# Attention products between two turns of row tiles, and the feed-forward work dealt out anew

### What does this kernel compute?

```python
for t in range(S):
    cur = einsum('bhd,bhe->bhde', u * k[t], v[t])
    y[t] = einsum('bhd,bhde->bhe', r[t], state + cur)
    state = w[t][..., None] * state + einsum('bhd,bhe->bhde', k[t], v[t])
x = y.transpose(0, 2, 1, 3).reshape(3072, 384)
x = ((x @ w1) * (x @ w2) @ w3) @ w_out
h = x @ w_in
out = (h * clip(h + 3, 0, 6) / 6) @ w_out2
```

### Which lines change?

The full-row products of `pe_y` no longer stand at its head but between the two turns. Both turns are now in slot 5, and no feed-forward work stands between them; the work of slots 5 and 6 follows behind the second turn. The shares of the nine slots are dealt out anew, their sum being 24.8 in both versions of `FF1_WEIGHT`. The flag that starts an accumulation moves from the full-row products to the row tiles of the first turn. In rounds 0 and 1 the shares stay, and those of slots 5 and 6 stand behind the second turn.

```diff
--- before.py
+++ after.py
@@ -47,8 +47,8 @@
 FOLD_BEHIND = ((2, 2, 2, 2, 1, 2, 2, 3, 3), (4, 4, 2, 2, 1, 2, 2, 3, 3))
 FOLD_LATE = FOLD_EARLY + sum(sum(x) for x in FOLD_BEHIND)
 
-FF1_WEIGHT = (2.9, 3.4, 3.1, 3.3, 2.3, 2.6, 0.8, 2.6, 3.8)
-FF1_FIRST = (2.9, 3.4, 3.1, 3.3, 2.3, 1.4, 0.8, 3.0, 4.6)
+FF1_WEIGHT = (3.4, 4.0, 3.2, 3.5, 2.9, 1.2, 0.6, 2.4, 3.6)
+FF1_FIRST = (3.1, 3.6, 3.1, 3.4, 2.6, 1.0, 0.6, 3.0, 4.4)
 
 
 def tile_work(m):
@@ -334,38 +334,42 @@
         last.then_inc(pe_S, 1)
 
 
-    def pe_y(pe, n, g, turn):
+
+
+    def pe_y(pe, n, g):
 
         dst = (PT[:, :], HB[:, 0, :])
         sources = [(1, mid[:])] + ([(0, state[:, g])] if n >= NG else [])
-        for bb in range(GB if turn == 0 else 0):
+        for turn in range(2):
+            if turn:
+                pe.wait_ge(pe_turn, n + 1)
             for half, source in sources:
-                for p in range(PAIRS):
-                    q, at = bb * PAIRS + p, 2 * T + half * HALF
-                    nc.tensor.matmul(dst[bb][p * HD:(p + 1) * HD, at:at + HALF], source[:, q, HD:2 * HD],
-                                     X[n % 2][:, 0, q, half * HALF:(half + 1) * HALF],
-                                     start=(half == 1), stop=False, skip_group_check=True)
-
-        for half, source in sources:
-            for bb in range(GB):
-                o = (bb + turn) % 2
-                rows = slice(*HEAD[o])
-                for p in range(PAIRS):
-                    q, at = bb * PAIRS + p, o * T + half * HALF
-                    nc.tensor.matmul(dst[bb][p * HD:(p + 1) * HD, at:at + HALF], source[rows, q, 0:HD],
-                                     X[n % 2][rows, 0, q, half * HALF:(half + 1) * HALF],
-                                     start=False, stop=False, skip_group_check=True)
-        for o in range(2):
-            for plane in range(2):
                 for bb in range(GB):
-                    half = (bb + turn) % 2
-                    rows = slice(*ROWS[half])
+                    o = (bb + turn) % 2
+                    rows = slice(*HEAD[o])
                     for p in range(PAIRS):
-                        q, at = bb * PAIRS + p, (2 if plane else o) * T + half * HALF
-                        last = nc.tensor.matmul(dst[bb][p * HD:(p + 1) * HD, at:at + HALF],
-                                                nv[rows, plane, bb, 2 * p + o, :], AS[rows, o * Q + q, :],
-                                                start=False, stop=True, skip_group_check=True)
-        last.then_inc(pe_Y if turn else pe_turn, 1)
+                        q, at = bb * PAIRS + p, o * T + half * HALF
+                        nc.tensor.matmul(dst[bb][p * HD:(p + 1) * HD, at:at + HALF], source[rows, q, 0:HD],
+                                         X[n % 2][rows, 0, q, half * HALF:(half + 1) * HALF],
+                                         start=(turn == 0 and half == 1), stop=False, skip_group_check=True)
+            for o in range(2):
+                for plane in range(2):
+                    for bb in range(GB):
+                        half = (bb + turn) % 2
+                        rows = slice(*ROWS[half])
+                        for p in range(PAIRS):
+                            q, at = bb * PAIRS + p, (2 if plane else o) * T + half * HALF
+                            last = nc.tensor.matmul(dst[bb][p * HD:(p + 1) * HD, at:at + HALF],
+                                                    nv[rows, plane, bb, 2 * p + o, :], AS[rows, o * Q + q, :],
+                                                    start=False, stop=True, skip_group_check=True)
+            last.then_inc(pe_Y if turn else pe_turn, 1)
+            for half, source in sources if turn == 0 else []:
+                for bb in range(GB):
+                    for p in range(PAIRS):
+                        q, at = bb * PAIRS + p, 2 * T + half * HALF
+                        nc.tensor.matmul(dst[bb][p * HD:(p + 1) * HD, at:at + HALF], source[:, q, HD:2 * HD],
+                                         X[n % 2][:, 0, q, half * HALF:(half + 1) * HALF],
+                                         start=False, stop=False, skip_group_check=True)
 
     def pe_x_rest(pe, n, g, par):
 
@@ -400,10 +404,7 @@
         elif slot == 5:
             pe.wait_ge(*((act_mid, n + 1) if n < NG else (dve_mid, n + 1 - NG)))
             pe.wait_ge(dve_dg, n + 1)
-            pe_y(pe, n, g, 0)
-        elif slot == 6:
-            pe.wait_ge(pe_turn, n + 1)
-            pe_y(pe, n, g, 1)
+            pe_y(pe, n, g)
         elif slot == 8 and n < EARLY:
             pe_x_rest(pe, n, g, n // NG % 2)
 
```

### What did one profiled run look like?

How to read it: one execution, slowest core, us unless ns; L and a number is a source line. 1 busy time by engine, 2 the same in 40 slices (tenths; PEclk the granted TensorE clock), 3 DMA queues, 4 the chain that set the end, 5 groups by cost and what they waited for, 6 DMA issues and landing times.

```text
span 856.5 us, 19091 instructions
## 1 busy us (share of the span) xinstructions
PE 841.8 (98%) x8235; PEld 671.4 (78%) x8235; DVE 498.1 (58%) x633; ACT 343.3 (40%) x678; POOL 111.5 (13%) x86
## 2 busy tenths in 40 slices
PE   8989999999999999999999999999999999999998
PEld 5655778777777777787888888888888888888886
DVE  6687779888888888882254533433433433433332
ACT  2456353452552543552344433323333323333322
POOL 1111314323323323321000000000000000000000
PEclk9899999999999999999999999999999999999999
DMA  9754134043153252202102001001000000000001
GB/s 326 282 141 118 40 80 115 7 117 82 41 118 70 52 119 62 59 26 112 76 1 110 1 1 38 0 1 38 1 1 37 1 1 37 0 0 36 0 0 38
DMA packets 12270, 51.02 MB, mean 60 GB/s; under 512 B 1856, under 2 KB 1984, under 8 KB 10464
## 3 DMA queue, kind: packets, MB, share of 16 engines
q1 hardware_dynamic: 11904, 48.83, 19.7%
q10 hardware_dynamic: 288, 1.05, 0.3%
HBM read 45.16 MB, written 4.72 MB: 58 GB/s over the span
## 4 chain that ended last, share of the span: by engine, by line
PE 84%; DVE 11%; issue 2%; DMA 1%; ACT 1%; DVEq 0%; ACTq 0%
PE bank L948 23%; PE bank L734 19%; PE bank L970 11%; PE bank L747 9%; PE HB L970 8%; DVE X L538 5%; PE PT L970 4%; PE HB L310 2%; PE bank L821 2%; PE HB L331 2%; DVE T L542 1%; DVE XR L622 1%; DMA X<-in_rkT 1%; PE HB L320 1%; PE PT L365 1%
## 5 line engine op out<-in xcount | busy, mean ns | idle before, releaser
L1151 DVE SCALAR_TENSOR_TENSOR graw<-gt,bank 128x512 f32<-128x512 f32 x95 | 65.3, 688 | 169.3 <-ACT gt L1058 169.3
L1058 ACT ACTIVATE gt<-bank 128x512 f32<-128x512 f32 x95 | 56.8, 598 | 179.3 <-PE bank L948 179.3
L734 PE MATMUL bank<-xh,w12h 128*128 128x512 f32 x288 | 114.8, 399 | 0.3 <-DVE ab L774 0.3
L734 PE MATMUL bank<-xh,w12l 128*128 128x512 f32 x288 | 114.3, 397 | 0.0
L734 PE MATMUL bank<-xl,w12h 128*128 128x512 f32 x288 | 113.8, 395 | 0.0
L948 PE MATMUL bank<-zh,wih 128*128 128x512 f32 x288 | 112.0, 389 | 0.0
L948 PE MATMUL bank<-zl,wih 128*128 128x512 f32 x288 | 112.0, 389 | 0.0
L948 PE MATMUL bank<-zh,wil 128*128 128x512 f32 x288 | 112.0, 389 | 0.0
L1153 DVE TENSOR_TENSOR gl<-graw,gh 128x512 fp32r<-128x512 f32 x95 | 65.8, 692 | 66.4 <-ACT gh L1062 66.4
L1062 ACT ACTIVATE gh<-graw 128x512 fp32r<-128x512 f32 x95 | 60.0, 632 | 72.0 <-DVE graw L1151 72.0
L538 DVE TENSOR_TENSOR X<-X,T 128x1024 f32<-128x1024 f32 x60 | 83.7, 1394 | 3.2 <-ACT XR L432 0.9
(11 more groups left out here) (139 smaller groups left out, 1477.8 us busy)
## 6 DMA issues: line engine op xcount, KB each, us to landing
nrk<-in_rk SPq DMA_DIRECT2D x11, 768.0 KB, 7.5
X<-in_rkT SPq DMA_DIRECT2D x20, 384.0 KB, 7.0
nv<-in_vp SPq DMA_DIRECT2D x12, 512.0 KB, 3.7
out_y<-osb SPq DMA_DIRECT2D x18, 256.0 KB, 2.1
W<-in_wT SPq DMA_DIRECT2D x22, 192.0 KB, 3.6
w<-in_w3T SPq DMA_DIRECT2D x8, 512.0 KB, 9.3
w12raw<-in_w SPq DMA_DIRECT2D x3, 1024.0 KB, 14.1
wiraw<-in_w_in SPq DMA_DIRECT2D x1, 3072.0 KB, 10.2
```

The source lines that it names most:

```text
L734: last = nc.tensor.matmul((pa if kind == "a" else pb)[:, :], lhs, (xh, xl, xh)[part][par][:, kk, :], start=(i == 0), stop=(i == UP // 2 - 1))
L1058: nc.scalar.activation(gt[:], hb[f % 2][:, :], ACT.Relu, bias=3.0).then_inc(act_t, 1)
L1151: nc.vector.scalar_tensor_tensor(graw[:], gt[:], 6.0, hb[f % 2][:, :], ALU.min, ALU.mult).then_inc(dve_g, 1)
```

### How long did it take before?

| | us |
|---|---|
| median of 3 runs | 860.49 (859.8 to 860.61) |
| profiled execution | 858.23 |
| its span in the trace | 856.5 |
| TensorE matmul busy (PE) | 841.8 (98%) |
| VectorE busy (DVE) | 498.1 (58%) |
| ScalarE busy (ACT) | 343.3 (40%) |

### What did the forecast say?

TensorE was taken to set the end, so time moves by its boundaries and waits: 3.0 us saved on boundaries and 1.0 on waits, 4.0 us faster in sum, giving 856.5 us, range 853.5 to 860.2.

### Did it help?

Slower: a run takes 1.6% more time than it did.

The changed kernel takes 872.1 us (median of four runs, 869.36 to 873.86) against 860.14 us before, a ratio of 1.0161 (95% interval 1.0136 to 1.0187). It is slower by about 12 us; the forecast was 4 us faster, with at most 860.2 us.

A forecast was written before the change was run, and what follows sets the result against it.

The forecast's parts named there:

- y taken as its matmuls plus boundaries: TensorE's y in each round: matmuls unchanged in number and size, so time moves only by what boundaries and waits cost.
- the wait for the first turn: Before the second turn of y on TensorE: should be hidden behind the full-row products put between the turns.
- The boundaries saved: One pair of small-large steps on TensorE goes, 0.35 us, against 0.1 more around full-row products: net 0.25 times 12 rounds.
- The wait of the second block products for VectorE's XR: Their weight load waits 2.5 us in total; 1.7 us more filling per round after y removes most, counted as 1.0 us.
- less filling before y: Before y in each round 1.7 us less filling stands, where VectorE waited for TensorE; no cost was counted.
- The way to the other side: Copies of moved a and b tiles queue on ScalarE and VectorE: 0.5 us in ten rounds, 862.5 us; slower given 0.10.

### Why was the prediction wrong?

The changed kernel took 872.1 us where 856.5 was forecast, 1.6% slower (ratio 1.0161, interval 1.0136 to 1.0187) and not 0.5% faster. The forecast counted 3.0 us for boundaries between small and large products that the change saves, and 1.0 us for a wait that it fills. Two of its steps failed in what they left out.

*The main cause.* The change put two limits in the rounds that were not there before, and a round takes the longer of the two. TensorE's own work is still 32.5 us a round; where its instructions run out in y it is 33.8 to 34.4 us. On VectorE's side a round takes 33.8 to 33.9 us, because two multiplications of the feed-forward block moved ahead of the round's own work in its queue. Before the change a round took 32.8 us on average. Seven rounds in the middle took 229.4 us before and 238.6 after. With only five products moved back to other slots, which frees VectorE's queue, they took 235.7 us, with only a pause of five large products in y 236.3, with both 229.1, and the kernel 858.4 us, the time of before (ratio 1.0005, 0.9988 to 1.0022). Either limit alone keeps most of the loss.

*First failed step: y taken as its matmuls plus boundaries.* The forecast put the full-row products between the two turns, let them hide the wait for the first turn, and counted nothing else. The wait was hidden: from the full-row products to the second turn it is about 0.1 us beyond their own pace. But the large products between the turns had done more than separate them: they were 3 us in which the next instructions could arrive. Without them y is 224 matmuls in 2.8 us, and in eight of twelve rounds TensorE stood still for 1.3 to 1.9 us after 140 to 211 of them (rounds 0 and 1, whose y takes no earlier state, have 176 in all). Adding 128 instructions far ahead of the rounds moved the gaps to other rounds, adding 256 left them at the same matmul; so they hang on the place in the instruction stream, in pieces of 256. The Trainium skill (Runtime: NRT & Kernel Launch, Instruction fetch mechanics) states that instruction memory is refilled in 16 KiB blocks of 256 instructions. The trace agrees, with 61 packets for 1.00 MB, one packet more for 256 added instructions, and gaps that repeat after 256.

*The boundaries saved: 0.25 us in each of 12 rounds, 3.0 us.* The mechanism was right, the size too large: in rounds without a gap TensorE's own work was 32.47 us (33.88 less a wait of 1.41) against 32.57 in a round of before without a wait, 0.1 us. Over 12 rounds that is about 1.2 us, an estimate.

*The wait of the second block products for VectorE's XR: most of it was to go, 1.0 us.* It did go. It came back as a wait of the first block products, 1.41 us in each of the two later rounds whose y had no gap.

*Second failed step: less filling before y, where VectorE waited for TensorE rather than the reverse, was put at no cost.* It counted products and did not ask in which slot a feed-forward tile ends. With the new shares two of the four `b` products end one slot earlier, and VectorE takes its work in order. In round 7 it stood 2.87 us for ScalarE's copy of `a` (which ScalarE takes after sixteen diagonals and a square) with the round's diagonal behind it, and 1.10 us for TensorE with the pair products behind it. So it reached the result of y 4.1 us after that was written, and TensorE stood 1.41 us. About 1.0 us of that is one 128x128 product that took 1.38 us instead of 0.35 beside GpSimd, whose own work the moved `ab` had made late. It was slow in all seven rounds of both kernels with the new slots (as changed, and with the pause alone) and in none with the old ones. The new slots are shown to be the cause; how much is the order and how much the slower work was not tried apart.

*The way to the other side* named just this queueing, at 0.5 us in each of ten rounds and 862.5 us (ten such stalls on top of 856.5 make 861.5). VectorE's limit is 1.1 us above the old round, and the starved instruction stream, which was not on the list, stood beside it.

The rest of the 12.9 us between the two profiled executions lies around these rounds: 1.9 us by the second block products of round 2, 1.1 in rounds 2, 3 and 11, and 0.7 behind the last y, where three more products of 512 columns are left.

### What carries over to other kernels?

A large product between groups of small ones also buys time for the instruction stream: count the instructions of an uninterrupted run of small matmuls, not only their time, before taking the large ones out. When work is dealt to slots anew, ask for each engine behind it where the results now fall in its queue, and what then runs beside them; five products of 108 decided over 1.1 us of a round. And when a fix of one suspect brings little, look for a second limit of nearly the same length before acquitting the first.

### What did the runs show of the hardware?

- TensorE ran dry without any semaphore: in the gap of round 8 of the changed kernel the packet of instructions moved at 306.4 us and work went on at 309.3, 2.9 us later; in the other rounds it was 2.1 to 2.7 us. The profile shows such a gap only as "issue", between two matmuls of one line. The Trainium skill (Runtime: NRT & Kernel Launch, Instruction fetch mechanics) gives TensorE room for 2048 instructions. Here it ran dry after 280 to 422 instructions of y (140 to 211 matmuls with their loads), and 89 to 143 of them after the last packet had begun to move, so in these runs no such store was ahead of it.
- A standstill can be followed by a lower clock. After the gap of 1.43 us in round 1 of the changed kernel (it ended at 64.84 us) the granted clock was 1.00 until 66, and then 0.50, the lower level of 1.2 GHz, for 3.4 us, as the windows of the changed kernel show. At half the clock that is about 1.7 us lost, an estimate. The other seven gaps of this kernel had no such stretch behind them. With five products moved there was one, after a gap of 1.64 us in round 2. With 32 products added ahead of all work there were three: at a gap of 3.70 us in round 0, after a gap in y (271.3 us) and after a wait for VectorE (315.3 us). Why these and not the others stays open.

```profile
65.00:66.00 1.00, 1.00 (x38) 0.78 (x27) 0.49 (x1) 0.49 (x2) 0.04 (x1) 1.00 0.06 16
66.00:69.40 3.40, 3.40 (x6) 1.68 (x6) 3.16 (x7) 0.38 (x1) 0.00 (x0) 0.50 0.46 154
```

- VectorE's work of seven rounds grew from 197.6 to 204.9 us with the same operations. In round 7 of the changed kernel the product of W and SQ took 2.19 us, where it takes 1.23 before the change, while GpSimd's subtraction ran beside it (264.75 to 267.00 us). A product of 128x128 took 1.38 instead of 0.35 beside GpSimd's work from 273.36. The Trainium skill (SBUF — State Buffer, Who interferes with whom) says that a VectorE instruction with two inputs in SBUF contends with a GpSimd instruction that reads SBUF; the trace agrees. That the moved `ab` brought these pairs together was seen in the traces and not tried by itself.
